# Weighing the next attention unit in two halves around the finish of this one

### What does this kernel compute?

```python
for t in range(S):                        # B, H, S, D = 2, 8, 768, 40
    m_new = np.maximum(f_gate[:, :, t] + m, i_gate[:, :, t])
    f_stab = np.exp(f_gate[:, :, t] + m - m_new)
    i_stab = np.exp(i_gate[:, :, t] - m_new)
    C = f_stab[:, :, None, None] * C + i_stab[:, :, None, None] * np.einsum('bhd,bhe->bhde', vt, kt)
    n = f_stab[:, :, None] * n + i_stab[:, :, None] * kt
    denom = np.maximum(np.abs(np.einsum('bhd,bhd->bh', n, qt)[:, :, None]), 1.0)
    y[:, :, t] = o * np.einsum('bhde,bhe->bhd', C, qt) / denom        # o = sigmoid(o_gate)
x = y as (1536, 320)
h = x @ w_in; x = (h * sigmoid(1.702 * h)) @ w_out                    # 320 -> 2048 -> 320
out = sum over e of p[:, e] * (relu(x @ w1[e]) @ w2[e])               # 4 experts, 320 -> 1024 -> 320
```

### Which lines change?

The weighing becomes two entries, WEIGH_A and WEIGH_B. In the stage alone VectorE weighs half A of the next unit before it finishes this one, and half B after that; the fade follows half B. On TensorE the state product comes before the second maxima of the next unit, and the warming matmuls are 21 in place of 28. ScalarE's copies of weights come later in its list. Beside the feed-forward tiles, VectorE weighs after it has evacuated the down tile of the slot (in up slots it still weighs first), and the arguments (ARGS) are made one slot earlier.

```diff
--- before.py
+++ after.py
@@ -77,16 +77,16 @@
 
 
 
-(ARGS, MAXIMA_A, MAXIMA_B, EXPS_A, EXPS_B, CARRIED, KEYS, SCORE, WEIGH, INTER, STATE, FADE, GATE, VALUES_A, VALUES_B,
- FINISH, TRANSPOSE, HI, LO, WARM) = range(20)
+(ARGS, MAXIMA_A, MAXIMA_B, EXPS_A, EXPS_B, CARRIED, KEYS, SCORE, WEIGH_A, WEIGH_B, INTER, STATE, FADE, GATE, VALUES_A, VALUES_B,
+ FINISH, TRANSPOSE, HI, LO, WARM) = range(21)
 
 
 CORE_IN_GROUP = (2, 12, 20, 27)
 CORE_SLOT = {UPG * (g + 1) + q: GSLOTS * g + at for g in range(HOSTS) for q, at in enumerate(CORE_IN_GROUP)}
-OFFSETS = {ARGS: -5, CARRIED: -4, KEYS: -4, EXPS_A: -3, EXPS_B: -2, GATE: -1, WEIGH: -1,
+OFFSETS = {ARGS: -6, CARRIED: -4, KEYS: -4, EXPS_A: -3, EXPS_B: -2, GATE: -1, WEIGH_A: -1, WEIGH_B: -1,
            VALUES_A: 0, VALUES_B: 0, INTER: 1, STATE: 1, FINISH: 1, FADE: 2, TRANSPOSE: 3}
-IN_SLOT = (ARGS, CARRIED, KEYS, EXPS_A, EXPS_B, GATE, WEIGH, VALUES_A, VALUES_B, INTER, SCORE, FINISH, STATE, FADE, TRANSPOSE)
-EARLY = (WEIGH,)
+IN_SLOT = (ARGS, CARRIED, KEYS, EXPS_A, EXPS_B, GATE, WEIGH_A, WEIGH_B, VALUES_A, VALUES_B, INTER, SCORE, FINISH, STATE, FADE, TRANSPOSE)
+EARLY = (WEIGH_A, WEIGH_B)
 
 
 def beside_table():
@@ -109,17 +109,19 @@
 
 
 UP_PART, DOWN_PART = 0, 1
-ALONE_PE = ((0, MAXIMA_B), (0, SCORE), (4, WARM),
-            (0, VALUES_A), (1, MAXIMA_A), (0, VALUES_B), (1, SCORE), (1, MAXIMA_B), (0, STATE), (2, WARM),
-            (1, VALUES_A), (2, MAXIMA_A), (0, TRANSPOSE), (1, VALUES_B), (2, SCORE), (2, MAXIMA_B), (1, INTER), (1, STATE), (2, WARM),
-            (2, VALUES_A), (3, MAXIMA_A), (1, TRANSPOSE), (2, VALUES_B), (3, SCORE), (3, MAXIMA_B), (2, INTER), (2, STATE), (2, WARM),
-            (3, VALUES_A), (2, WARM), (2, TRANSPOSE), (3, WARM), (3, VALUES_B), (4, SCORE), (3, INTER), (3, STATE),
-            (7, WARM), (3, TRANSPOSE), (6, WARM))
-ALONE_ACT = ((0, EXPS_A), (0, EXPS_B), (0, HI, UP_PART), (0, GATE), (1, EXPS_A), (1, EXPS_B), (0, HI, DOWN_PART), (1, GATE),
-             (2, EXPS_A), (0, TRANSPOSE), (2, EXPS_B), (2, GATE), (3, EXPS_A), (1, TRANSPOSE), (3, EXPS_B),
-             (1, HI, UP_PART), (3, GATE), (2, TRANSPOSE), (4, EXPS_A), (3, TRANSPOSE))
-ALONE_DVE = ((0, WEIGH), (0, FINISH), (0, FADE), (1, WEIGH), (0, TRANSPOSE), (1, FINISH), (1, FADE), (2, WEIGH),
-             (1, TRANSPOSE), (2, FINISH), (2, FADE), (3, WEIGH), (2, TRANSPOSE), (3, FINISH), (3, TRANSPOSE), (3, FADE))
+ALONE_PE = ((0, MAXIMA_B), (0, SCORE), (3, WARM),
+            (0, VALUES_A), (1, MAXIMA_A), (0, VALUES_B), (1, SCORE), (0, STATE), (1, MAXIMA_B),
+            (1, VALUES_A), (2, MAXIMA_A), (0, TRANSPOSE), (1, VALUES_B), (2, SCORE), (1, INTER), (1, STATE), (2, MAXIMA_B),
+            (2, VALUES_A), (3, MAXIMA_A), (1, TRANSPOSE), (2, VALUES_B), (3, SCORE), (2, INTER), (2, STATE), (3, MAXIMA_B),
+            (3, VALUES_A), (4, WARM), (2, TRANSPOSE), (3, VALUES_B), (4, SCORE), (3, INTER), (3, STATE),
+            (8, WARM), (3, TRANSPOSE), (6, WARM))
+ALONE_ACT = ((0, EXPS_A), (0, EXPS_B), (0, GATE), (0, HI, UP_PART), (1, EXPS_A), (1, EXPS_B), (1, GATE),
+             (2, EXPS_A), (0, TRANSPOSE), (0, HI, DOWN_PART), (2, EXPS_B), (2, GATE),
+             (3, EXPS_A), (1, TRANSPOSE), (1, HI, UP_PART), (3, EXPS_B), (3, GATE), (2, TRANSPOSE), (4, EXPS_A), (3, TRANSPOSE))
+ALONE_DVE = ((0, WEIGH_A), (0, WEIGH_B), (1, WEIGH_A), (0, FINISH), (1, WEIGH_B), (0, FADE),
+             (2, WEIGH_A), (0, TRANSPOSE), (1, FINISH), (2, WEIGH_B), (1, FADE),
+             (3, WEIGH_A), (1, TRANSPOSE), (2, FINISH), (3, WEIGH_B), (2, FADE),
+             (2, TRANSPOSE), (3, FINISH), (3, TRANSPOSE), (3, FADE))
 ALONE_POOL = ((0, KEYS), (0, LO, UP_PART, 0), (1, CARRIED), (0, LO, UP_PART, 1), (1, KEYS), (0, LO, UP_PART, 2),
               (0, LO, DOWN_PART, 0), (2, CARRIED), (2, KEYS), (0, LO, DOWN_PART, 1), (1, LO, UP_PART, 0),
               (3, CARRIED), (3, KEYS), (4, ARGS), (1, LO, UP_PART, 1), (4, CARRIED), (4, KEYS), (1, LO, UP_PART, 2))
@@ -764,11 +766,11 @@
 
                 return num_banks(u)[half][:, 0:HV].rearrange("p (h d) -> p h d", h=HALF)
 
-            if stage == WEIGH:
+            if stage in (WEIGH_A, WEIGH_B):
+                half = int(stage == WEIGH_B)
                 dve.wait_ge(sco_done, u + 1)
-                for half in range(2):
-                    dve.wait_ge(exp_done, 2 * u + half + 1)
-                    v.tensor_tensor(pT[:, s, half, :], score_banks(u)[half][:, :], pT[:, s, half, :], ALU.mult).then_inc(p_done, 1)
+                dve.wait_ge(exp_done, 2 * u + half + 1)
+                v.tensor_tensor(pT[:, s, half, :], score_banks(u)[half][:, :], pT[:, s, half, :], ALU.mult).then_inc(p_done, 1)
             if stage == FADE and passed_on(u):
                 dve.wait_ge(num_done, 2 * u + 2)
                 dve.wait_ge(state_done, passed_before(u) + 1)
@@ -815,7 +817,7 @@
             for slot, (kind, q, i) in enumerate(SLOTS_OF[g]):
                 stages = BESIDE.get((g, slot), ())
                 for u, stage in stages:
-                    if stage in EARLY:
+                    if stage in EARLY and kind == "up":
                         attention(u, stage)
                 if kind == "up":
 
@@ -840,7 +842,7 @@
                     lq, li = SLOTS_OF[g][slot - 1][1:]
                     lo1(dve, v, g, lq, li, UPB[li][:, 0:w])
                 for u, stage in stages:
-                    if stage not in EARLY:
+                    if stage not in EARLY or kind == "down":
                         attention(u, stage)
                 if kind == "down" and q == HB1 - 1 and i >= 1:
                     out_lo(g, i - 1)
```

### What does the profiler show before the change?

How to read it: one execution, slowest core, us unless ns; L and a number is a source line. 1 busy time by engine, 2 the same in 40 slices (tenths; PEclk the granted TensorE clock), 3 DMA queues, 4 the chain that set the end, 5 groups by cost and what they waited for, 6 DMA issues and landing times.

```text
span 630.0 us, 9345 instructions
## 1 busy us (share of the span) xinstructions
PE 612.0 (97%) x3771; PEld 549.9 (87%) x3776; DVE 253.0 (40%) x549; ACT 168.1 (27%) x361; POOL 175.9 (28%) x123
## 2 busy tenths in 40 slices
PE   8888999999999999999999999999999999999998
PEld 5776788798988989998999999999989999999997
DVE  3223453445544565546333333333333333333332
ACT  5212464435533343323111111111031111111110
POOL 4224385571633324665032112301320000000000
PEclk9656999999999999999999999999999999999999
DMA  7356212222020012221001100110100000000012
GB/s 251 118 189 233 87 38 92 98 79 85 33 97 2 1 50 93 93 93 41 28 24 42 51 5 37 51 43 1 55 37 1 0 1 1 0 1 1 0 43 84
DMA packets 10832, 35.89 MB, mean 57 GB/s; under 512 B 1448, under 2 KB 3400, under 8 KB 10792
## 3 DMA queue, kind: packets, MB, share of 16 engines
q1 hardware_dynamic: 10792, 35.32, 16.1%
HBM read 33.25 MB, written 2.06 MB: 56 GB/s over the span
## 4 chain that ended last, share of the span: by engine, by line
PE 92%; POOL 4%; DVE 2%; issue 1%; ACT 0%; DVEq 0%; POOLq 0%
PE bank L510 12%; PE bank L512 12%; PE bank L511 12%; PE bank L502 10%; PE bank L503 10%; PE bank L501 10%; PE bank L498 6%; PE bank L499 5%; PE bank L465 4%; PE bank L443 2%; PE bank L474 2%; PE bank L452 2%; POOL g_lo L315 1%; PE bank L483 1%; POOL up_lo L935 1%
## 5 line engine op out<-in xcount | busy, mean ns | idle before, releaser
L510 PE MATMUL bank<-dn_hi,g_lo 128*128 128x320 f32 x576 | 179.1, 311 | 0.2 <-POOL dn_lo L944 0.2
L512 PE MATMUL bank<-dn_hi,g_hi 128*128 128x320 f32 x576 | 178.0, 309 | 0.0
L511 PE MATMUL bank<-dn_lo,g_hi 128*128 128x320 f32 x576 | 177.9, 309 | 0.0
L739 ACT ACTIVATE g_hi<-bank 128x512 fp32r<-128x512 f32 x96 | 57.4, 598 | 272.1 <-PE bank L503 272.1
L913 DVE SCALAR_TENSOR_TENSOR g_lo<-bank,g_hi 128x512 fp32r<-128x512 f32 x96 | 66.1, 691 | 117.8 <-ACT g_hi L739 117.8
L502 PE MATMUL bank<-xT,up_lo 128*128 128x512 f32 x288 | 112.3, 390 | 0.0
L503 PE MATMUL bank<-xT,up_hi 128*128 128x512 f32 x288 | 112.2, 390 | 0.0
L501 PE MATMUL bank<-xT,up_hi 128*128 128x512 f32 x288 | 112.2, 390 | 0.0
L510 PEld LDWEIGHTS bank<-dn_hi,g_lo 128*128 128x128 f32 x576 | 108.2, 188 | 1.5 <-POOL dn_lo L944 0.3
L511 PEld LDWEIGHTS bank<-dn_lo,g_hi 128*128 128x128 f32 x576 | 108.2, 188 | 1.1
L512 PEld LDWEIGHTS bank<-dn_hi,g_hi 128*128 128x128 f32 x576 | 108.1, 188 | 0.0
(11 more groups left out here) (108 smaller groups left out, 562.1 us busy)
## 6 DMA issues: line engine op xcount, KB each, us to landing
up_raw<-up_d SPq DMA_DIRECT2D x12, 768.0 KB, 5.0
dn_raw<-down_d SPq DMA_DIRECT2D x12, 640.0 KB, 3.9
kvo<-kvo_d SPq DMA_DIRECT2D x12, 488.0 KB, 3.4
negB<-floors_d SPq DMA_DIRECT2D x8, 512.0 KB, 3.8
qk<-qk_d SPq DMA_DIRECT2D x24, 160.0 KB
carB<-carries_d SPq DMA_DIRECT2D x20, 80.0 KB
out_d<-acc SPq DMA_DIRECT2D x2, 640.0 KB, 3.4
out_d<-acc SPq DMA_DIRECT2D x4, 160.0 KB, 2.0
```

Source lines behind the costliest of these rows:

```text
L510: mm(dst[:, 0:DM], g_lo[:, par, f, toks], dn_hi[s][:, f, :], start=f == 0, stop=False)
L511: mm(dst[:, 0:DM], g_hi[:, par, f, toks], dn_lo[s][:, f, :], start=False, stop=False)
L512: last = mm(dst[:, 0:DM], g_hi[:, par, f, toks], dn_hi[s][:, f, :], start=False, stop=f == NF - 1)
L739: go(g_hi[:, j % 2, f, :], UPB[f][:, :], ACT.Relu).then_inc(hi2_done, 1)
```

### What were the times without the change?

| what | before |
|---|---|
| median of three runs | 635.96 us (628.46, 636.02, 635.96) |
| the profiled execution: its own time | 632.02 us |
| the profiled execution: span | 630.0 us |
| TensorE busy in the span | 612.0 us (97%) |
| VectorE, ScalarE, GpSimd busy | 253.0, 168.1, 175.9 us |
| granted TensorE clock by 40ths of the span | 9656 in the first four, 9 in the others |

### What was predicted before the run?

The prediction took TensorE to bound the kernel (612.0 us busy of 630.0). Waits 8, clock 15 and dropped warming matmuls 1, less 1 for loads, made 23 us off 635.96: about 613 us, range 606 to 627.

### Faster or slower?

Run time went down by 3.9%.

| what | before | after |
|---|---|---|
| median | 635.98 us (4 runs, 628.46 to 636.02) | 609.08 us (4 runs, 607.74 to 610.13) |
| ratio | | 0.9613, 95% interval 0.9556 to 0.9671 |
| profiled execution: its own time, span | 632.02, 630.0 us | 607.74, 605.8 us |
| TensorE busy | 612.0 us | 595.0 us |
| first matmul of the first feed-forward tile starts at | 66.44 us | 42.67 us |

What follows compares the result with a forecast made beforehand.

Steps and rivals of the forecast that it cites:

- The mechanism: First stage: weighing the first half before the finish, second maxima on TensorE meanwhile, removes three waits and keeps the clock at 1.00.
- the clock's term: First stage: 30.3 us of busy time at about half clock should stay at 1.00, taking about 15 us less.
- The values' waits for the weighing: First stage: three waits of the next unit's values product for VectorE's weighing, 8.0 us together, should go, all on the path.
- the warming matmuls dropped: TensorE, units of attention alone: a few warming matmuls fewer, 1 us off.
- Loads coming closer together: DMA, at 236 to 252 GB/s in crowded stretches, must come closer together: about 1 us lost from the gain.
- The work beside the feed-forward tiles: Beside these tiles TensorE hardly waits: evacuating down tiles first and moving the arguments, under 1 us either way.
- The way to no gain: Clock falls anyway at another hole (late load, second weighing waiting): only 8 us come, 628 us; chance within 2% 0.17.

### Why was the prediction right?

The change was forecast to take 23 us off, to 613 us, within 606 to 627; it took 24.2 us off the profiled span and 26.9 us off the median, which is now 609.08 us. The mechanism is the one that was forecast. That the sum came so near is in part luck: the clock's term came out 1.3 us smaller than forecast (13.7 against 15) and the rest 2.1 us larger (10.1 against 8).

**The main cause.** TensorE bounds the kernel. In its first stage, where four units of attention run alone, it stood idle three times because the values product waited for VectorE's weighing (8.0 us together); the change closes these three holes. The larger part of the gain is the clock that the first hole dropped. With the three holes filled by warming matmuls, and nothing else touched, the kernel took 618.29 us against 634.77 before, and the granted clock stayed at 1.00. With one hole of 2.9 us put back into the changed kernel, the time rose from 609.08 to 622.66 us, with TensorE busy without a pause but at a granted clock of 0.50 from 24 to 48 us. The prediction had read this from the trace of before: fully busy at 1.00 from 12 to 16 us, half idle from 16 to 20, then 0.50.

**The sum, term by term.**
- The values' waits for the weighing, forecast 8 us, and the warming matmuls dropped, forecast 1 us: the waits are gone, and VectorE's order alone removes them (613.41 us with only its list changed, the weighing in halves). Of the first feed-forward tile's start, 10.1 us are left beyond what filling the holes gave, with the 1.5 us of the load below already taken off. In the kernel before, each hole lasted about 3.5 us from the end of the state product to the values, and warming matmuls covered the start of it; the two parts were not measured apart.
- The half clock, forecast 15 us: with the holes filled it was worth 13.7 us. In the changed kernel it shows within the 17.0 us of busy time gone, which also hold the seven warming matmuls.
- Loads coming closer together, forecast 1 us lost: 1.5 us, the scores of unit 4 waiting for their load. With one load of 640 KB moved behind it the wait was gone and the kernel took 606.31 us.
- The work beside the feed-forward tiles, forecast under 1 us: about 0.3 us by the traces, not told from nothing.

**What was off by 4 us.** The 23 us were taken off the median of before, but they were counted in an execution of 632.02 us, 4 us under that median. Run again, the kernel before took 632.1 to 632.5 us at a mean clock of 0.970 and 634.7 to 635.0 us at 0.965: by these clocks the second kind spends about 44 us at half clock (an estimate, 0.035 x 632.9 / 0.5, with its span), the first about 38 (0.030 x 630.2 / 0.5). So the clock term of the longer executions is larger than the one in the trace, which had 0.970; taking 23 off the traced time itself would have given 609. For the executions behind the median of 635.98 us the clock is not on record, nor is it known why one of them took 628.46 us.

**The way to no gain.** The prediction named a clock that falls at another hole, with a late load and a second weighing that waits for the exponentials as examples, at 628 us. VectorE does wait for the exponentials (0.46 us ahead of one second weighing), but the values behind it start without a wait. The late load is there, but its hole of 1.5 us is near the end of the stage. In the changed kernel's four executions the mean clock was 1.000, 0.997, 0.997 and 0.994, with 607.74 to 610.13 us; without that wait it was 1.000 throughout, with 606.11 to 606.49 us. So it costs up to some 4 us, not the 15 us of clock that the forecast gave up for such a hole.

The Trainium skill, in "TensorE: Matmul & The Clock Gate" (section "HAM oscillation — how this bites in real kernels"), says that an idle gap in TensorE's work can throttle the clock again and that the work after the gap then runs cold; the run with one hole put back agrees, with 0.50 granted over the 24 us behind it.

### What carries over to other kernels?

When the bounding engine shows a busy share near 100%, look at the granted clock beside it: busy time at half clock is lost time, and 17 of the 24 us won here were counted as busy. A wait ahead of TensorE can be worth more than its own length: here 2.9 us of it put the next stage 14.8 us later, since the work behind it ran slowly until the clock came back. So price a hole by where the clock recovers, and test it by filling the hole with idle matmuls before reordering anything. After closing one, look at which wait comes last now: here it was a load that another, less urgent load stood in front of.

### What was not expected of the hardware?

Busy time did not bring the clock back. Behind the single hole that was put back into the changed kernel, TensorE was busy 12.00 of 12 us twice, from 24 to 48 us, and stayed at 0.50. Its work there was mostly small matmuls in 32-bit floats (the scores 40x128, the values 128x42), with three single mask matmuls (bf16, 128x512) among them, until the first warming matmul at 47.40. The clock rose between 48 and 52 us (0.73 over the stretch), after four warming matmuls in a row (bf16, 128x512, 1.91 us). In the kernel before it likewise rose only in the stretch with five warming matmuls, between 58.5 and 59 us (0.71). That these raised it was not tried by itself. With the clock at 1.00 the same mix of work kept it there, in the changed kernel from 12 to 32 us.

The same Trainium skill page ("What's actually happening") says that sustained activity releases the throttle. Of the activity that the profile shows as busy time this case's traces say otherwise: 24.00 us of it, unbroken, did not.

A hole of 1.2 to 1.5 us, too, was followed by a fall of the clock in some executions (to 0.52 and 0.57 behind the load of unit 4) and not in others (1.00 in the profiled execution of the changed kernel, with the same wait).
